# Fused attention and expert kernel: order of the head's loads, left-over copies by DMA, and balancing rounds on other pairs

## What was changed

It moves loads of the head and spreads the output-gate loads over the units (`sp`), makes the first `rhs` tile in one operation instead of eight (`dve`), sets the pads of slots 1 to 3 behind the masks (`pool`), and changes the numbers of warming matmuls. The two left-over copies of each token block go from GpSimd (`rest_high`) to two DMA copies (`rest_copies`) into other rows, and ScalarE and DVE then take their operands from there, one or more steps later. The balancing rounds run on pairs 6, 7, 9, 10, 11, 13, 14, 15 instead of 8 to 15.

```diff
@@ -71,7 +71,7 @@
     LW = 13 * E
     BP = NTB * PP
     NP = E * BP
-    ROUND_AT = list(range(8, 16))
+    ROUND_AT = [6, 7, 9, 10, 11, 13, 14, 15]
     ROUNDS = len(ROUND_AT)
     U_IT = 4
     NEG = -1.0e30
@@ -304,10 +304,11 @@
         y_read = sem("y_read")
         xd = sem("xd")
         xa = sem("xa")
-        xp = sem("xp")
+        xrest = [sem(f"xrest{tb}") for tb in range(NTB)]
+        XREST = 2 * 16
         xm = sem("xm")
         xl = sem("xl")
-        XD, XA, XP, XM, XL = 7, 6, 2, 4, 4
+        XD, XA, XM, XL = 7, 6, 4, 4
         lg_ready = sem("lg_ready")
         lg_max = sem("lg_max")
         top_ready = sem("top_ready")
@@ -523,7 +524,6 @@
             load_qk(0)
             sp.dma_start(cf[:], f_gate.rearrange("b h (c s) -> (b h c) s", s=L)).then_inc(chunk_in, 16)
             sp.dma_start(ci[:], i_gate.rearrange("b h (c s) -> (b h c) s", s=L)).then_inc(chunk_in, 16)
-            load_v(0)
             load_qk(1)
             load_gates_out(0, range(B))
             load_qk(2)
@@ -531,6 +531,7 @@
             sp.wait_ge(copied_ok, 2)
             sp.wait_ge(parts0_ok, 1)
             first_rows(sp, 0, (-1, PARTS - 1))
+            load_v(0)
             first_rows(sp, 1, (-1, *range(PARTS)))
             sp.wait_ge(parts_ok, 1)
             sp.dma_start(parts_d.rearrange("b h c s k t -> (b h c) s k t"), parts[:]).then_inc(bounced, 16)
@@ -542,28 +543,29 @@
             chunk_rows(sp, 1, 0)
             chunk_rows(sp, 1, 1)
             load_v(2)
+            sp.wait_ge(x_done, 1)
+            chunk_rows(sp, 2, 0)
+            load_qk(U_IT)
+            sp.wait_ge(x_done, 2)
+            chunk_rows(sp, 2, 1)
             load_gates_out(0, range(B, U_IT))
+            load_v(3)
             first_w1(0)
-            load_v(3)
             first_w2(0)
-            for c in range(2, NC):
-
-                for b in range(B):
-                    n = B * c + b
-                    sp.wait_ge(x_done, n - 2 * B + 1)
-                    chunk_rows(sp, c, b)
+            for n in range(2 * B, NU):
+                if n > U_IT:
                     load_qk(n)
-                    if n == U_IT:
-                        load_gates_out(1)
-                    if n == 2 * U_IT - 1:
-                        load_gates_out(2)
-                    load_v(n)
-                    if n == U_IT + 1:
-                        first_w1(1)
-                    if n == U_IT + 2:
-                        first_w2(1)
-                    if n == U_IT + 3:
-                        first_w1(KT)
+                load_v(n)
+                load_gates_out(n // U_IT, (n % U_IT,))
+                if n + B < NU:
+                    sp.wait_ge(x_done, n - B + 1)
+                    chunk_rows(sp, (n + B) // B, n % B)
+                if n == U_IT + 1:
+                    first_w1(1)
+                if n == U_IT + 2:
+                    first_w2(1)
+                if n == U_IT + 3:
+                    first_w1(KT)
             for a in range(KT):
                 sp.dma_start(wgf[:, a, 0:E], w_gate[a * HK:a * HK + P, :]).then_inc(wg_in, 16)
                 for side in range(2):
@@ -572,7 +574,24 @@
             sp.wait_ge(xlo_done, NU)
             for p in PREP:
                 load_mlp_pair(p)
-            for s in range(HALVES, STAGES):
+            def rest_copies(tb):
+
+                sp.wait_ge(xd, XD * tb + 6)
+                for k in range(2):
+                    sp.dma_start(xraw_of(tb, 0)[k * R32:(k + 1) * R32],
+                                 xraw_of(tb, 2)[2 * R32:3 * R32]).then_inc(xrest[tb], 16)
+
+            for p in PREP[:-1]:
+                load_pair(HALVES, p)
+            rest_copies(0)
+            load_pair(HALVES, PREP[-1])
+            rest_copies(1)
+            for p in PREP[:2]:
+                load_pair(HALVES + 1, p)
+            rest_copies(2)
+            for p in PREP[2:]:
+                load_pair(HALVES + 1, p)
+            for s in range(HALVES + 2, STAGES):
                 for p in PREP:
                     load_pair(s, p)
 
@@ -639,8 +658,7 @@
                 at_least(pool, st_done, n - 1)
                 pool.tensor_tensor(sd[b][:], st[b][:], heads_of(decp[:]), ALU.mult).then_inc(sd_done, 1)
 
-            for j in range(U_IT):
-                slot_pads(j).then_inc(pads, 1)
+            slot_pads(0).then_inc(pads, 1)
             pool.memset(cut_row[:], 0.0).then_inc(consts, 1)
             pool.wait_ge(consts, MASK + 1)
             where(cut_row, ALU.is_ge, NEG, -M0, -1)
@@ -649,6 +667,8 @@
             pool.wait_ge(consts, CUTS)
             for s in range(2):
                 pool.tensor_copy(lhs[s][:], cut_row[:].unsqueeze(1).to_broadcast([P, B, L])).then_inc(lhs_ok, 1)
+            for j in range(1, U_IT):
+                slot_pads(j).then_inc(pads, 1)
             pool.wait_ge(pads, U_IT)
             pool.wait_ge(blank, 1)
             corner(0)
@@ -743,14 +763,6 @@
                 low_of(low[:, 4:, :], raw[:, 4:, :], high[:, 4:, :]).then_inc(xl, 1)
                 low_of(low[:, 1, :], raw[:, 1, :], high[:, 1, :]).then_inc(xl, 1)
 
-            def rest_high(tb):
-
-                pool.wait_ge(xd, XD * tb + 6)
-                pool.tensor_copy(xop_of(tb, 0)[2 * R32:3 * R32], xraw_of(tb, 2)[2 * R32:3 * R32]).then_inc(xp, 1)
-                pool.wait_ge(xp, XP * tb + 1)
-                pool.tensor_copy(xop_of(tb, 2)[R32:2 * R32], xraw_of(tb, 2)[2 * R32:3 * R32]).then_inc(xp, 1)
-                pool.wait_ge(xp, XP * (tb + 1))
-
             def scale_acc(tb):
 
                 pool.wait_ge(o_read, JT + (tb + 1) * JT)
@@ -762,16 +774,13 @@
                 mlp_low(p)
             pair_low(HALVES, 0)
             pair_low(HALVES, 2)
-            rest_high(0)
             main_sums(0)
             main_lows(0)
             main_sums(1)
-            rest_high(1)
             pair_low(HALVES, 1)
             pair_low(HALVES, 3)
             main_lows(1)
             main_sums(2)
-            rest_high(2)
             pair_low(HALVES + 1, PREP[0])
             main_lows(2)
             for p in PREP[1:]:
@@ -874,10 +883,14 @@
             exponentials(1, 0)
             out_gate(3)
             high_parts(0, 1)
-            high_piece(PIECE_OF[U_IT - 1])
             for n in range(U_IT, NU):
                 i, j = n // U_IT, n % U_IT
-                act_unit(i, j)
+                if n == U_IT:
+                    qk_copies(i, j)
+                    high_piece(PIECE_OF[U_IT - 1])
+                    high_parts(i, j - 2)
+                else:
+                    act_unit(i, j)
                 if n in PIECE_OF:
                     high_piece(PIECE_OF[n])
                 if n < NU - 1:
@@ -949,8 +962,8 @@
 
             def x2_first(tb):
 
-                act.wait_ge(xd, XD * tb + 6)
-                act.copy(xop_of(tb, 2)[0:R32], xraw_of(tb, 2)[2 * R32:3 * R32]).then_inc(xa, 1)
+                act.wait_ge(xrest[tb], XREST)
+                act.copy(xop_of(tb, 2)[0:2 * R32], xraw_of(tb, 0)[0:2 * R32]).then_inc(xa, 1)
 
             def x2_high(tb):
 
@@ -993,9 +1006,9 @@
                             pair_w2_high(HALVES, 1)
                         if tb > 0 and f == 3:
                             x2_low_side(tb - 1)
-                        if tb > 0 and f == 5:
+                        if tb > 0 and f == 6:
                             x2_first(tb - 1)
-                        if tb == 1 and f == 7:
+                        if tb == 2 and f == 0:
                             x2_high(0)
                             x2_high_sums(0)
 
@@ -1062,9 +1075,7 @@
                 if n == 1:
                     pair_s_high(s, 3)
                     x2_low_side(2)
-                if n == 3:
-                    x2_first(2)
-                if n == 4:
+                if n == 5:
                     x2_high(2)
 
             def closing(n):
@@ -1088,7 +1099,9 @@
                     act.activation(gmax[:, 1:2], max_ps, ACT.Copy, scale=-1.0).then_inc(max_ok, 1)
                     act.wait_ge(max_ok, 1)
                     act.activation(pg[:], pg[:], ACT.Exp, bias=gmax[:, 1:2]).then_inc(p_exp, 1)
-                if n == 4:
+                if n == 3:
+                    x2_first(2)
+                if n == 5:
                     x2_high_sums(2)
 
             act.wait_ge(xl, XL)
@@ -1117,14 +1130,9 @@
             dve.memset(ab[:, 1, 0:1], 0.0)
             dve.memset(ab0[:, 1, 0:1], 0.0)
 
-            def fill(s, b):
-
-                for h in range(H):
-                    last = dve.tensor_scalar(rhs[s][:, b, h, :], at_row[:], head_rows[:, h:h + 1], None, ALU.add)
-                return last
-
             dve.wait_ge(consts, HEADS)
-            fill(0, 0).then_inc(fill_ok, 1)
+            dve.tensor_tensor(rhs[0][:, 0, :, :], at_row[:].unsqueeze(1).to_broadcast([P, H, L]),
+                              head_rows[:].unsqueeze(2).to_broadcast([P, H, L]), ALU.add).then_inc(fill_ok, 1)
 
             def link0(ins, n):
 
@@ -1313,10 +1321,10 @@
 
```

(14 more changed lines are left out.)

## What the kernel has to compute

```python
# attention: q, k, v (2, 8, 768, 40); gates (2, 8, 768); o_gate like q
for t in range(S):
    m_new = maximum(f_gate[:, :, t] + m, i_gate[:, :, t])
    f_stab = exp(f_gate[:, :, t] + m - m_new)
    i_stab = exp(i_gate[:, :, t] - m_new)
    m = m_new
    C = f_stab * C + i_stab * einsum('bhd,bhe->bhde', vt, kt)
    n = f_stab * n + i_stab * kt
    denom = maximum(abs(dot(n, qt)), 1.0)
    y[:, :, t] = sigmoid(o_gate[:, :, t]) * (C @ qt) / denom
# network: x (1536, 320), w_in (320, 2048), w_out (2048, 320)
h = x @ w_in
x = maximum(0.01 * h, h) @ w_out
# experts: w_gate (320, 8), w1 (8, 320, 1024), w2 (8, 1024, 320)
logits = x @ w_gate
P = exp(logits - logits.max())
for _ in range(8):
    P /= P.sum(1, keepdims=True) + 1e-09
    P /= P.sum(0, keepdims=True) + 1e-09
    P *= N / E
out = sum(P[:, e:e+1] * (maximum(x @ w1[e], 0) @ w2[e]) for e in range(E))
```

## Baseline

| | before |
|---|---|
| time, median of 3 | 938.76 us |
| profiled execution | 938.88 us, its span 937.2 us |
| TensorE busy | 927.0 us, 99% |
| DVE, ScalarE, GpSimd busy | 641.6, 354.6, 440.8 us |
| granted TensorE clock | 1.000 |

### Profiler output for the unedited kernel

How to read it: one execution, slowest core, us unless ns; L and a number is a source line. 1 busy time by engine, 2 the same in 40 slices (tenths; PEclk the granted TensorE clock), 3 DMA queues, 4 the chain that set the end, 5 groups by cost and what they waited for, 6 DMA issues and landing times.

```text
span 937.2 us, 16725 instructions
## 1 busy us (share of the span) xinstructions
PE 927.0 (99%) x6508; PEld 888.2 (95%) x6518; DVE 641.6 (68%) x1071; ACT 354.6 (38%) x671; POOL 440.8 (47%) x489
## 2 busy tenths in 40 slices
PE   8999999999999999999999999999999999999998
PEld 6999888888899999999999999999999999999998
DVE  7877444468778799876667666666666666667665
ACT  6665534354444333233332432333243233323221
POOL 4452321067688644577533651663365166336000
PEclk9999999999999999999999999999999999999999
DMA  7980321011010112021101211110111111110000
GB/s 126 216 145 2 93 65 34 1 35 34 1 51 19 35 35 68 1 66 36 55 15 35 58 44 36 34 44 26 34 52 52 35 35 34 35 34 1 29 29 29
DMA packets 82796, 42.39 MB, mean 45 GB/s; under 512 B 54270, under 2 KB 82302, under 8 KB 82718
## 3 DMA queue, kind: packets, MB, share of 16 engines
q1 hardware_dynamic: 82542, 41.23, 17.1%
q10 hardware_dynamic: 176, 0.10, 0.0%
HBM read 39.13 MB, written 2.11 MB: 44 GB/s over the span
## 4 chain that ended last, share of the span: by engine, by line
PE 86%; DVE 7%; SPq 3%; issue 1%; DMA 1%; ACT 1%; POOL 0%; DVEq 0%; POOLq 0%
PE psB L1730 11%; PE psB L1731 11%; PE psB L1732 11%; PE psA L1643 9%; PE psA L1716 8%; PE psA L1715 8%; PE psA L1714 8%; PE psA L1713 8%; PE psB L1662 2%; PE psB L1663 2%; PE psB L1664 2%; DVE gl L1433 2%; PE psB L1669 1%; PE psB L1668 1%; PE psA L1523 1%
## 5 line engine op out<-in xcount | busy, mean ns | idle before, releaser
L693 POOL TENSOR_TENSOR wst<-raw_w,wst 128x128 fp32r<-128x128 f32 (+2 forms) x192 | 164.6, 870 | 294.7 <-ACT wst L920 172.7
L1730 PE MATMUL psB<-w2s,gh 128*128 128x320 f32 x768 | 238.8, 311 | 0.2 <-DVE gl L1433 0.2
L1732 PE MATMUL psB<-w2s,gl 128*128 128x320 f32 x768 | 237.3, 309 | 0.0
L1731 PE MATMUL psB<-w2s,gh 128*128 128x320 f32 x768 | 237.3, 309 | 0.0
L1433 DVE SCALAR_TENSOR_TENSOR gl<-part,gh 128x512 fp32r<-128x512 f32 x192 | 160.3, 875 | 63.9 <-ACT gh L1034 63.3
L1034 ACT ACTIVATE gh<-part 128x512 fp32r<-128x512 f32 x192 | 110.9, 625 | 244.6 <-DVE part L1427 244.5
L1715 PE MATMUL psA<-xop,wst 128*128 128x256 f32 x672 | 190.2, 283 | 0.0
L1716 PE MATMUL psA<-xop,wst 96*128 96x256 f32 x672 | 190.2, 283 | 0.0
L1714 PE MATMUL psA<-xop,wst 128*128 128x256 f32 x672 | 190.2, 283 | 0.0
L1713 PE MATMUL psA<-xop,wst 128*128 128x256 f32 x672 | 190.0, 283 | 0.0
L1730 PEld LDWEIGHTS psB<-w2s,gh 128*128 128x128 f32 x768 | 144.6, 188 | 0.8 <-DVE gl L1433 0.4
(11 more groups left out here) (204 smaller groups left out, 1375.4 us busy)
## 6 DMA issues: line engine op xcount, KB each, us to landing
raw_w<-in_moe_w_dram SPq DMA_DIRECT2D x32, 320.0 KB, 3.3
raw_w<-in_moe_w_dram SPq DMA_DIRECT2D x32, 256.0 KB, 2.6
raw_w<-in_moe_w_dram SPq DMA_DIRECT2D x96, 64.0 KB, 2.5
qs<-in_q_dram SPq DMA_DIRECT2D x12, 160.0 KB, 3.5
ks<-in_k_dram SPq DMA_DIRECT2D x12, 160.0 KB, 3.8
vz<-in_v_dram SPq DMA_DIRECT2D x12, 160.0 KB, 4.1
og<-in_o_gate_dram SPq DMA_DIRECT2D x12, 160.0 KB, 4.0
out_dram<-acc SPq DMA_DIRECT2D x5, 320.0 KB, 2.3
```

Source lines behind the costliest of these rows:

```text
L693: return pool.tensor_tensor(dst, raw, high.bitcast(F32), ALU.subtract)
L1730: pe.matmul(bank, gh[:, slot, cols], w2[:, f, 0, :], start=first, stop=False)
L1731: pe.matmul(bank, gh[:, slot, cols], w2[:, f, 1, :], start=False, stop=False)
L1732: last = pe.matmul(bank, gl[:, slot, cols], w2[:, f, 0, :], start=False, stop=end)
```

## Measured

Run time went down by 0.51%.

The changed kernel takes 933.74 us (median of 6, 933.70 to 933.91) against 938.59 us for the kernel before (median of 6 beside it, 938.16 to 939.93): 0.9949 of it, 95% interval 0.9939 to 0.9959, or 4.85 us less. The profiled execution took 933.91 us; its span is 932.2 us, 5.0 less than before.

A forecast was written before the change was run, and what follows sets the result against it. The prediction took TensorE to bound the kernel, busy 927.0 of 937.2 us, so only its gaps could be won. Its terms 2.7 + 0.5 + 1.4 = 4.6 took 938.76 to about 934.2; it predicted 934.3 us, range 932.3 to 937.0.

The forecast's parts named there:

- The head: Attention head: earlier rows and keys win 2.7 us of TensorE waiting, and a shorter first exponent tile wins 0.5 us.
- three waits for exponent rows: Attention head: TensorE waits 2.7 us in total for rows coming back from DRAM; all of it counted as won.
- The fill: Start of the attention head's chain: one DVE operation replaces eight, 0.9 us less 0.4 for a moved value load: 0.5.
- The balancing: Expert pairs: pairs 8 and 12 no longer norm rows beside their reads of output blocks, counted as 1.4 us won.
- two waits for normed rows: Balancing rounds in the expert pairs: TensorE waits 1.4 us in total for these rows; all counted as won.
- The left-over copies: Copies moved from GpSimd to the load queue and ScalarE: TensorE loses nothing there now, so nothing counted.
- The feared side: Pair 8, third token block: copies wait for a 5 us DMA landing without slack, about 940.5 us; slower at chance 0.05.

## Looking back

### Why the prediction was right

The forecast was 934.3 us, 4.5 less than before, by a sum of 4.6; the kernel takes 933.74 us, 4.85 less. The places and the mechanism were right, but the closeness of the total is partly luck: the head brought 0.6 us less than its terms, the expert pairs 1.0 us more than theirs.

- **The cause.** TensorE bounds the kernel and does the same 6508 matmuls; the change closes its gaps. It closes them at two places: in the attention head, where the network now starts 2.57 us earlier, and in expert pairs 5 to 14, where 2.39 us go. The two make up the 4.96 us between the spans of the profiles.

- **The head: forecast 2.7 + 0.5 = 3.2 us, measured 2.57.** The prediction counted all of TensorE's three waits for exponent rows, and added 0.5 for the shorter fill of the first exponent tile. All three waits did go: the rows of the fifth unit are issued 4.50 us earlier (19.36 instead of 23.86), and those of the ninth at 41.46 instead of 51.12, no longer behind four output-gate loads. The lead over the kernel before was 0.47 us at the fourth unit, rose by 1.46 at the fifth and by 1.20 between the sixth and the ninth, but fell by 0.55 from the fifth to the sixth. There TensorE now waits for DVE's results, in two waits of 0.24 and 0.20 us that lengthen the way through them by 0.8 us. The step that was off is taking a wait's length as its worth, without asking what the engine would wait for next.

- **The parts of the head overlap.** With the whole old load order back, the kernel took 936.08 us (934.58 to 935.33 at full clock), and TensorE waited 1.96 us for the ninth unit's rows, longer than in the kernel before (1.25), since it came there sooner. With only the fifth and sixth unit's rows back behind the weights it took 934.88 (934.25 the middle one at full clock), beside 933.71 for the changed kernel on that chip. With the first tile filled by eight operations again it took 934.60 (934.48 at full clock). The intervals of the last two overlap that of the changed kernel, so the sizes are rough.

- **The fill: the 0.5 came, but only in part from the fill.** The prediction took 0.9 for one operation instead of eight, less 0.4 for the value load moved between the first rows. The one operation takes 1.22 us instead of 2.31, and the scan behind it starts 0.78 us earlier (3.60 instead of 4.38), since the gates land at 3.58 us. But with eight operations again and all else changed they took only 1.82, and the scan started at 3.81: about 0.2 of the 0.78 us are the one operation's. The rest came with something else of the change; the traces point to the pads that GpSimd no longer sets beside the fill, a part that the prediction gave no worth and that no kernel put back alone. The moved value load takes 0.47 us of the queue, so the third unit's rows leave no earlier than before (16.48 us against 16.50), and TensorE now waits for them.

- **The balancing: forecast 1.4 us, measured more.** The prediction took the two waits for normed rows and no more. In lengths of pairs without a wait the old placement lost 1.29 us in pair 13 and 0.68 in pair 14, 1.97 together, because the weight loads behind a wait and the first matmuls after it run late too. With the rounds back on pairs 8 to 15 and all else changed, pairs 0 to 17 took 133.39 us instead of 131.31, 2.08 more. Here the mechanism was right for pair 13, and the term was too small by 0.6 to 0.7. Pair 14's rows had no reads of output tiles ahead of them: DVE normed them beside GpSimd in 2.80 us instead of 1.01.

- **The left-over copies: forecast nothing, measured 0.3 to 1.3 us.** This step was wrong: "TensorE loses nothing there now". In the kernel before TensorE lost 0.58 us in pairs 5 and 6, of which only 0.22 showed as a wait. With the left-overs put back in the changed kernel, pairs 0 to 17 took 1.29 us more: 0.57 in pairs 5 and 6, and 0.69 in pair 8, whose column sums waited 0.60 us for normed rows.

- **Why the change is a joined one.** From the four pair sums (before 133.70, only the rounds put back 133.39, only the left-overs put back 132.60, changed 131.31), the left-overs alone are worth 0.31 us, the rounds alone 1.10, and both 2.39. The 0.98 us between 2.39 and their sum belong to neither: rounds that begin at pair 6 need a DVE that is not behind with the left-overs there. Whether it is the DMA copies or the later place of DVE's low part (2.45 us in pair 3 before, 3.00 us behind the output reads of pair 4 after) was not tried apart. The traces point to the copies: with them on GpSimd, four other low parts on DVE in pairs 4 and 5 took 6.1 us instead of 3.1.

- **The feared side.** A late third token block in pair 8, which the prediction priced at 940.5 us, did not come: pair 8 is 7.24 us long, 0.14 over a pair with column sums, and TensorE has no wait for the copies. Nor does the price follow from its own numbers, since 934.2 and a landing of 5 us make 939.2.

What is left open: how the head's 2.57 us split among its parts to better than half a microsecond, and what the moved pads, the order of ScalarE's copies and the numbers of warming matmuls are worth, none of which was put back alone.

### What to carry to other kernels

A wait in a list is neither the floor nor the ceiling of what its removal brings. Count the time from milestones of the bounding engine (unit starts, pair lengths against an undisturbed one), which holds what waits leave out: here 1.97 us of pair length stood behind 1.4 us of waits, and 0.58 us behind 0.22. Ahead of taking a wait as won, ask what would be waited for next; in the head DVE's results took back 0.8 us. When a step is put back to price it, look whether it takes its old time again: the eight fills took 1.82 us and not 2.31, so more than the fill had changed. And look at what a moved load stands next to: the new order brought one unit's keys 0.1 us ahead of their use, where the old one had 1.45 us. Where a shared engine like DVE carries several side jobs, price their places together: two moves worth 0.3 and 1.1 us alone brought 2.4 us as a pair.

### What the runs showed of the hardware

A short gap of TensorE in the head can cost more than its length. With the rows of the fifth and sixth unit put back behind the weights, TensorE waited 2.44 us for them. The granted clock was then 0.50 in 30 to 35 us and 0.85 in the five behind it, and sixteen score matmuls took 3.62 us instead of 1.95. That is 1.2 instead of 2.4 GHz, the two levels that the Trainium skill names (TensorE: Matmul & The Clock Gate, What's actually happening); the trace agrees, with 0.50. It did not take so long a wait: with the first tile filled by eight operations two waits of 0.48 and 0.20 us preceded a clock of 0.66 in 35 to 40 us. Nor was a wait enough: in the kernel before, one of 1.25 us left the clock at 1.00 in 55 to 60 us. Other executions of the same kernels had a mean clock of 1.000 and were shorter (with these rows behind the weights 933.57 us against 938.35), so such a drop cannot be read from the program alone.

Tiny DVE operations can take six times their time while GpSimd works. In the kernel before, DVE normed the rows of the round on pair 13 (first block) while GpSimd subtracted weights (second block); the same operation as the first had taken 0.17 us at 361.30 us, when GpSimd was idle:

```profile
367.29 1.05 DVE L1369 TENSOR_SCALAR rs<-rs 128x12 f32<-128x12 f32 x1
...
368.64 1.16 DVE L1371 TENSOR_TENSOR pg<-pg,rs 128x96 f32<-128x96 f32 x1
```

```profile
367.01 2.67 POOL L693 TENSOR_TENSOR wst<-raw_w,wst 128x512 fp32r<-128x512 f32 x2 [5.99 <-ACT wst L942]
```

The column sums of pair 14 waited 0.42 us for just these rows. The Trainium skill says that GpSimd shares its SBUF interfaces with VectorE, and that they contend when VectorE reads two SBUF inputs or runs in a two-port mode (GPSIMD Engine Reference, Key points). The trace fits, with 1.16 us against 0.26 for the two-input product; which rule held up the single-input operation, no run here tells. It is not only subtractions: at the start of the kernel before, the last two of the eight fills on DVE took 1.03 and 0.90 us while GpSimd set pads, and 0.53 and 0.40 us with most of the pads moved away; the six fills ahead of them took about 0.3 us each.
